# Score products of two batches in one matmul, with two mask operations in place of one

**Trace summary.** One profiled execution on the slowest core, in us unless ns is written; L12 is line 12 of the kernel. 1 busy time (PEld: TensorE's weight loads), 2 busy tenths in 40 slices (PEclk: granted clock), 3 DMA queues, 4 the chain that ended last, 5 costly groups with the idle time before them and its releaser, 6 DMA issues.

```text
span 1199.0 us, 41164 instructions
## 1 busy us (share of the span) xinstructions
PE 1098.1 (92%) x17964; PEld 913.5 (76%) x17964; DVE 578.5 (48%) x830; ACT 437.1 (36%) x738; POOL 455.6 (38%) x731
## 2 busy tenths in 40 slices
PE   3576767989989999999999999889999999999998
PEld 2465666767767777777777777677899999999997
DVE  7545557768545556554634333232434343434343
ACT  2432334445433344433443222143333333333332
POOL 3432139565757675758585500055101010010000
PEclk8666767999989999999999999999999999999999
DMA  6334324766677666666644453597201010100000
GB/s 98 60 61 76 54 48 125 206 161 191 178 186 193 164 160 176 163 159 175 188 135 127 133 177 117 163 329 254 76 1 49 1 48 0 48 0 22 0 22 22
DMA packets 207011, 136.25 MB, mean 114 GB/s; under 512 B 166016, under 2 KB 184192, under 8 KB 206848
## 3 DMA queue, kind: packets, MB, share of 16 engines
q1 hardware_dynamic: 194592, 126.33, 39.5%
q10 hardware_dynamic: 12256, 7.51, 2.3%
HBM read 107.61 MB, written 21.23 MB: 107 GB/s over the span
## 4 chain that ended last, share of the span: by engine, by line
PE 78%; issue 5%; DVE 5%; SPq 3%; ACT 3%; POOL 2%; DMA 2%; ACTq 1%; DVEq 0%; POOLq 0%
PE ps L457 6%; PE ps L446 6%; PE ps L1283 5%; PE ps L1282 5%; PE ps L1281 5%; PE ps L459 4%; PE ps L458 4%; PE ps L1301 4%; PE ps L1300 4%; PE ps L1302 4%; PE ps L503 2%; PE ps L460 2%; PE ps L591 2%; PE ps L461 2%; PE ps L505 2%
## 5 line engine op out<-in xcount | busy, mean ns | idle before, releaser
L187 POOL TENSOR_TENSOR ws<-ws,tmp 128x30 f32<-128x30 f32 (+5 forms) x270 | 160.2, 593 | 21.2
L184 POOL TENSOR_TENSOR tmp<-ws 128x30 f32<-128x30 f32 (+5 forms) x270 | 151.6, 562 | 20.0
L457 PE MATMUL ps<-x_a,gv 128*128 128x512 f32 x288 | 126.8, 440 | 19.6 <-DVE pair L887 11.2
L1363 DVE TENSOR_TENSOR g<-pair,ps 128x512 f32<-128x512 f32 x96 | 66.0, 688 | 134.3 <-ACT pair L1342 134.3
L1118 POOL CAST x_a<-x_in 128x1536 f32 (+1 forms) x6 | 8.8, 1470 | 320.0 <-PE ps L1304 190.4
L1283 PE MATMUL ps<-wo_hi,gv 128*128 128x320 f32 x384 | 118.7, 309 | 0.0
L1282 PE MATMUL ps<-wo_lo,gv 128*128 128x320 f32 x384 | 118.5, 309 | 0.0
L1281 PE MATMUL ps<-wo_hi,gv 128*128 128x320 f32 x384 | 118.2, 308 | 0.0
L459 PE MATMUL ps<-x_a,gv 128*128 128x512 f32 x288 | 115.4, 401 | 0.0
L458 PE MATMUL ps<-x_l,gv 128*128 128x512 f32 x288 | 114.9, 399 | 0.0
L1342 ACT ACTIVATE pair<-ps 128x512 f32<-128x512 f32 x96 | 57.5, 599 | 147.5 <-PE ps L1304 147.5
(11 more groups left out here) (144 smaller groups left out, 2355.4 us busy)
## 6 DMA issues: line engine op xcount, KB each, us to landing
gv<-gv_t SPq DMA_DIRECT2D x60, 768.0 KB, 5.7
wo<-wo_t SPq DMA_DIRECT2D x60, 320.0 KB, 3.4
gv_t<-gv SPq DMA_DIRECT2D x12, 768.0 KB, 4.5
winv_kb<-winv SPq DMA_DIRECT2D x120, 40.0 KB, 2.6
nat_w<-w_dram SPq DMA_DIRECT2D x96, 40.0 KB, 2.3
nat_v<-v_dram SPq DMA_DIRECT2D x192, 20.0 KB, 1.9
nat_r<-r_dram SPq DMA_DIRECT2D x192, 20.0 KB, 3.0
wo_t<-wo SPq DMA_DIRECT2D x12, 320.0 KB, 5.1
```

The costliest lines, as they stand in the source:

```text
L184: engine.tensor_tensor(tmp[:, 0:below, 0:j], ws[:, j + 1:C, j:j + 1].to_broadcast([T, below, j]), ws[:, j:j + 1, 0:j].to_broadcast([T, bel ...
L187: engine.tensor_tensor(ws[:, j + 1:C, 0:j], ws[:, j + 1:C, 0:j], tmp[:, 0:below, 0:j], ALU.add).then_inc(step, 1)
L457: mm(out, hi[:, cols], x_a[:, at0, m], start=m == 0, stop=False)
```

**Old kernel.**

| what | value |
| --- | --- |
| median of three runs | 1196.38 us |
| the profiled execution: its own time / its span | 1200.74 us / 1199.0 us |
| busy over the span: TensorE, VectorE, ScalarE, GpSimd | 1098.1, 578.5, 437.1, 455.6 us |
| TensorE busy in 0 to 80, 80 to 240, 240 to 640, 640 to 760 us | 42.98, 121.58, 389.93, 116.60 us |
| granted TensorE clock in the same stretches (share of full speed) | 0.74, 0.75, 0.99, 1.00 |
| VectorE busy in the same stretches | 49.43, 93.24, 223.89, 43.34 us |
| the `at`·`kbt` group: 1536 matmul records, median of one | 219 ns |
| the `rt`·`vut` group: 1536 matmul records, median of one | 219 ns |
| instruction loads, DMA queue 8 | 132 packets, 2.16 MB |

**Task.**

```python
for t in range(S):                                   # S = 768
    y[:, :, t] = np.einsum('bhd,bhde->bhe', rt, state)
    Sa = np.einsum('bhde,bhe->bhd', state, at)
    state = state * wt[:, :, None, :] - np.einsum('bhd,bhe->bhde', Sa, bt)
    state = state + np.einsum('bhd,bhe->bhde', vt, kt)
...
x = y as (batch * steps, 320)
x = (1 / (1 + np.exp(-(x @ w_gate))) * (x @ w_val)) @ w_out      # d_ff 1536
h = x @ w_in                                                    # d_ff 2048
return (h * (1 / (1 + np.exp(-1.702 * h)))) @ w_out2
```

**Patch.** The loop over the two batches of a pair is gone from both groups. One product now takes all 128 columns of the stationary tile and streams the 64 columns of both batches, so that it also computes the two blocks that pair one batch with the other. The two masks become two operations each, of 64 partitions, that pick the batch's own blocks out of the bank with a stride of 64 elements.

```diff
-                        for o in range(2):
-                            for z in range(Z):
-                                col, b0 = (i * J + j) * C, j * T + (2 * i + o) * C
-                                ins = mm(ps[half(o), Y0 + z, col:col + C], kbt[part(z), i, j * T + 64 * o:j * T + 64 * o + 64], at[part(z), ca % LEAD, b0:b0 + C],
-                                         start=True, stop=True)
+                        for z in range(Z):
+                            col, b0 = (i * J + j) * 2 * C, j * T + 2 * i * C
+                            ins = mm(ps[:, Y0 + z, col:col + 2 * C], kbt[part(z), i, j * T:(j + 1) * T], at[part(z), ca % LEAD, b0:b0 + 2 * C],
+                                     start=True, stop=True)
...
(the same for ps[:, X0 + y, ...] from vut and rt)
...
-        def scores(bank):
-            return ps[:, bank:bank + 2, 0:H * C].rearrange("p z (m t) -> p z m t", t=C)
-
-        masks = mask[:].unsqueeze(1).unsqueeze(1).to_broadcast([T, 2, H, C])
+        def masked(dst, bank):
+
+            for o in range(2):
+                rows = slice(2 * C * o, 2 * C * (o + 1))
+                own = ps[rows, bank:bank + 2, 0:2 * H * C].rearrange("p z (m o t) -> p z m o t", o=2, t=C)[:, :, :, o]
+                ins = vec.tensor_tensor(dst[rows], own, mask[rows].unsqueeze(1).unsqueeze(1).to_broadcast([2 * C, 2, H, C]), ALU.mult)
+            return ins
...
-                vec.tensor_tensor(lkt[:, ca % LEAD], scores(Y0), masks, ALU.mult).then_inc(lkb_out, 1)
+                masked(lkt[:, ca % LEAD], Y0).then_inc(lkb_out, 1)
...
-                vec.tensor_tensor(svu[:], scores(X0), masks, ALU.mult).then_inc(svu_out, 1)
+                masked(svu[:], X0).then_inc(svu_out, 1)
```

More of the change, by code:

```diff
@@ L680, in _ @@
                     for i in range(BP):
[L681 to L685, removed]
+                        for y in range(Y):
+                            col, b0 = (i * Q + q) * 2 * C, q * T + 2 * i * C
+                            ins = mm(ps[:, X0 + y, col:col + 2 * C], vut[part(y), i, q * T:(q + 1) * T], rt[part(y), b0:b0 + 2 * C],
+                                     start=True, stop=True)
                 ins.then_inc(pe_svu, 1)
```

**Forecast.** The prediction took TensorE as the limit from about 240 us on, and before that TensorE running out of instructions. Its terms, -3 - 12 + 6 + 3 = -6 us, gave 1190 us, range 1178 to 1204.

**After the run.** Run time went up by 1.8%.

The changed kernel takes 1221.35 us (1218.96 to 1225.31), the one before 1197.15 us (1195.56 to 1203.37). The ratio is 1.0181 with a 95% interval of 1.0143 to 1.0219: slower by about 22 us. The spans of the two profiled executions are 1199.0 and 1217.4 us, 18.4 us apart.

What follows compares the result with a forecast made beforehand.

Steps and rivals of the forecast that it cites:

- The price of a group: Score groups from about 240 us on: 32 records take about 0.97 us, 0.1 us less per group, 3 us saved.
- TensorE's doubled work: In both score groups: each product streams 64 columns in place of 32, so halved records do not halve TensorE's work; unsized.
- Instructions that run out early: Before about 240 us, gaps in some eight slots: 128 fewer instructions per slot save about 1.5 us each, 12 us.
- The second mask operation: Each group's extra 0.69 us on VectorE: nine exposed at the start, 6 us; later, where results are copied, 3 us.
- The way to the other side: Score groups: 64-column products overlap worse than four of 32; about 1.4 us a group, kernel 1211 us; chance of slower 0.26.

**Why the prediction was wrong.**

The prediction was a gain of 6 us, and the change lost about 22 us. The main cause: a group of score products takes 1.93 us of TensorE in place of 1.07 us, and from about 240 us on TensorE is the engine that everything waits for (before the change it was busy for 390 of the 400 us from 240 to 640 us). With the products changed and the masks left at one operation the kernel took 1212.1 us, against 1197.95 us before: 13 us, by the ratio of 1.011.

*The price of a group: the step that failed.* The prediction read that a 40-column record costs 11.7 ns and a 64-column one 16.7 ns, and carried that slope on to 128 columns: 30 ns a record, 0.97 us a group, 3 us saved. It measured 60 ns and 1.93 us. The slope came from two groups that both rotate through four tiles of 64 by 64, and the change leaves two tiles of 64 by 128. The prediction said that only two products can then share the array in place of four, and gave that no price. What the runs showed in its place: each tile needs a time of its own for a record, which goes by its weight columns, and the tiles in rotation spend these times side by side. With the old products reordered so that two tiles alternate, by rows, by columns or diagonally, a record took 28 ns and the kernel 9 to 12 us more, one timing each; with four tiles in a ring a record took 16.7 ns, as in the order of before. Read from the record starts inside the groups, a tile's time from one record to its next is 58 ns for 64 columns with two tiles and with four, 112 ns for 128 columns with two tiles, and 38 ns for the 40-column group. So the slope itself held, 0.83 ns a column from 40 to 64 and 0.84 ns from 64 to 128, and the factor of two between 30 and 60 ns is the halved number of tiles. Halving the records could not make up for both. The streamed columns, which the prediction named as TensorE's doubled work, did not count: with 32 of them in place of 64 against 128 weight columns a group still took 1.91 us and the kernel 1220.42 us, and with 64 of them against 64 weight columns on four tiles a group took 1.09 us.

The Trainium skill, page "TensorE: Matmul & The Clock Gate", section "LDWEIGHTS (loading the stationary operand)", gives a weight load about P / 1.2 ns for P columns, whatever the rows; an estimate from that figure is 33 ns for 40 columns, 53 ns for 64 and 107 ns for 128. At the full clock the trace agrees to about 5 ns, with 38, 58 and 112 ns from one record of a tile to its next, though no run measured a load by itself. The Trainium skill, page "TensorEngine Tiling (Array Packing)", section "Key Properties", says that different tiles load weights and multiply in parallel. The trace agrees: a tile's 58 ns are the same with two tiles and with four. A whole group, with its start and its end, gained 1.67 times from twice the tiles, 1.78 to 1.07 us.

*Instructions that run out early: held, the size partly by luck.* The prediction expected about 12 us back from gaps in which TensorE waits for nothing that the profile shows, as 128 instructions per slot fall away. The gaps went from 28.9 to 15.7 us in all. That TensorE ran out of instructions in them fits the trace before: each of the 16 gaps of over 0.3 us that fall inside a group of products ended 1.0 to 1.6 us after a 16 KB packet of the instruction queue had landed, and such packets came 3 to 10 us apart. What a packet held is not shown. Some of the gain came another way, which the prediction did not have: with the instructions of before and groups of 1.78 us (two tiles alternating by rows) the gaps fell as well, to 23.3 us. The longer groups took the gain back: between the first and the 8th chunk the changed kernel makes up only 4.4 us, since each of its groups there is longer as well.

*The second mask operation: held, and sized somewhat high.* The prediction had 0.69 us more per group, exposed in a few places only, for 9 us in all. With the two masks alone the kernel lost 5.5 us (ratio 1.0046, 1.0022 to 1.0071).

*The way to the other side.* It was named, products that overlap less, but sized at 1.4 us a group and 1211 us: it still let the two tiles overlap better than they do.

*The sum.* Between the two profiled executions TensorE is busy 38.2 us more and idle 19.8 us less, which makes their 18.4 us. The 48 groups, two for each of 24 chunks, have 41 us of the busy time at 0.86 us each. Of the idle time the gaps give back 13 us and the waits for the first feed-forward layer's products and sigmoids 8 us (19.1 to 10.9 us), for which the prediction had no term; the direct waits for masks take 3 us more (6.3 to 9.4 us), and smaller waits make up the rest. The medians of all runs lie 24.2 us apart; the sum here is that of the profiled pair.

**What to carry to other kernels.**

Merging small matmuls into fewer wider ones saves instructions, but for products this short TensorE's time goes by weight columns and by how many tiles of the array are in rotation; price the merged form by a group of the same tile shape, or take the time of one tile from another group and divide it by the tiles that are left. Order small products so that all four tiles take turns: here the order of the loops alone moved a group from 1.07 to 1.78 us. And before counting an instruction saving, ask what engine sets the time at each place: the gaps lay early, the longer groups cost their full length late.

**What was not expected of the hardware.**

The weight columns decide and the streamed ones do not, for products this small: at 128 weight columns a group took 1.93 us with 64 streamed columns and 1.91 us with 32, at 64 weight columns 1.07 us with 32 and 1.09 us with 64. Two tiles of 64 by 64 gave the same 28 ns a record whether they shared their rows, their columns or neither. A tile took 58 ns from one record to its next with 64 weight columns and 112 ns with 128; where the granted clock was 0.50 (106 to 110 us after the change) it took 213 ns with 128. Since 32 or 64 streamed columns made no difference to it, the part that grows goes by the weights; what the straight line through 38, 58 and 112 ns leaves over at no columns, about 5 ns, was not separated.
